# Weight residuals one step later in each half of a transform, first loads on two queues, and table sums moved behind an up projection

**Trace summary.** The page is one execution under the profiler, slowest core; times in us unless marked ns, Lnnn a source line. Parts: engine busy times, 40 slices in busy tenths (PEclk is TensorE's granted clock), DMA queues, the critical chain, the costliest instruction groups (busy, mean ns, idle before and its releaser), DMA issues. The chain is left out here.

```text
span 2747.2 us, 63062 instructions
## 1 busy us (share of the span) xinstructions
PE 2667.2 (97%) x22942; PEld 2421.1 (88%) x22942; DVE 1283.3 (47%) x3887; ACT 1169.8 (43%) x2479; POOL 643.5 (23%) x645
## 2 busy tenths in 40 slices
PE   6989899999999999999999999999999999999998
PEld 5878788999999999999999899999999999999997
DVE  8999875444444444444444443233332333333332
ACT  3656655444434444444444333333333333334333
POOL 2467574111111111111111111111111111111111
PEclk9989899999999999999999999999999999999999
DMA  8688655655545363625443143662613413163320
GB/s 283 200 243 262 209 184 195 220 204 189 194 163 183 113 234 100 213 86 188 159 152 130 41 144 97 240 219 67 233 48 104 174 49 136 63 234 120 101 79 30
DMA packets 253656, 431.57 MB, mean 157 GB/s; under 512 B 41742, under 2 KB 193059, under 8 KB 238628
## 3 DMA queue, kind: packets, MB, share of 16 engines
q1 hardware_dynamic: 225028, 351.62, 39.0%
q0 software_dynamic: 28320, 75.94, 7.6%
HBM read 768.41 MB, written 133.29 MB: 328 GB/s over the span
## 5 line engine op out<-in xcount | busy, mean ns | idle before, releaser
L1303 DVE SCALAR_TENSOR_TENSOR hT_low<-vbank,hT_high 128x512 bf16<-128x512 f32 (+1 forms) x412 | 276.7, 672 | 1133.6 <-ACT hT_high L1419 1133.6
L1449 ACT ACTIVATE yr<-rbank,meta 128x264 f32<-128x264 f32 (+1 forms) x206 | 98.3, 477 | 762.8 <-PE midbank L1504 740.1
L1281 POOL DMA_INDIRECT records<-yr,idx x199 | 193.6, 973 | 950.0 <-DVE idx L1361 820.2
L1281 POOL DMA_INDIRECT out<-yr,idx x199 | 193.5, 972 | 931.1 <-ACT yr L1449 888.7
L1303 DVE SCALAR_TENSOR_TENSOR hT_low<-rbank,hT_high 128x512 bf16<-128x512 f32 (+1 forms) x412 | 277.4, 673 | 235.8 <-ACT hT_high L1419 235.8
L1502 PE MATMUL rbank<-down_high,hT_low 128*128 128x264 bf16 (+1 forms) x1648 | 385.5, 279 | 0.0
L1504 PE MATMUL rbank<-down_low,hT_high 128*128 128x264 bf16 (+1 forms) x1648 | 382.0, 272 | 0.0
L1481 PE MATMUL vbank<-xT_low,up_high 128*128 128x256 bf16 (+1 forms) x1648 | 379.0, 273 | 0.0
L1481 PE MATMUL rbank<-xT_low,up_high 128*128 128x256 bf16 (+1 forms) x1648 | 376.5, 272 | 0.0
L1483 PE MATMUL vbank<-xT_top,up_low 128*128 128x256 bf16 (+1 forms) x1648 | 374.0, 270 | 0.0
L1483 PE MATMUL rbank<-xT_top,up_low 128*128 128x256 bf16 (+1 forms) x1648 | 371.7, 269 | 0.0
(11 more groups left out here) (233 smaller groups left out, 4395.9 us busy)
## 6 DMA issues: line engine op xcount, KB each, us to landing
up_high<-w_high SPq DMA_DIRECT2D x206, 1024.0 KB
down_high<-w_high SPq DMA_DIRECT2D x103, 1056.0 KB
up_low<-w_low SPq DMA_DIRECT2D x206, 512.0 KB
down_high<-w_high SPq DMA_DIRECT2D x103, 1024.0 KB
down_low<-w_low SPq DMA_DIRECT2D x103, 528.0 KB
down_low<-w_low SPq DMA_DIRECT2D x103, 512.0 KB
xt<-records SPq DMA_DIRECT2D x192, 258.0 KB, 3.0
raw<-in_weights SPq DMA_DIRECT2D x66, 249.0 KB, 3.0
```

The costliest lines, as they stand in the source:

```text
L1281: pool.indirect_dma_start(target, bass.IndirectOffsetOnAxis(idx[:, u % 4, s:s + 1], 0), yr[:, u % 4, s, lead:lead + width], None, bounds_c ...
L1303: nc.vector.scalar_tensor_tensor(hT_low[:, u % 2, 2 * i:2 * i + 2, 0:w], hbank[i][:].rearrange("p (c t) -> p c t", c=2)[:, :, 0:w], 0.0, h ...
L1449: y = nc.scalar.activation(yr[:, u % 4, s, 0:step_w], ybank[s][:, 0:step_w], ACT.Copy, scale=meta[:, u % 4, s, 0:1])
```

**Starting point.**

- median of 3 runs: 2745.0 us (2742.3 to 2748.01)
- profiled execution: 2749.2 us, span 2747.2 us
- busy, share of the span: PE 97%, DVE 47%, ACT 43%, POOL 23%
- 200 to 250 us (transform): PE 45.09, DVE 47.27, ACT 32.32 of 50 us
- 300 to 350 us (transform): PE 45.09, DVE 44.45, ACT 31.29 of 50 us
- 450 to 500 us (experts): PE 48.55, DVE 25.19, ACT 20.48 of 50 us

**Task.**

```python
X = np.fft.fft(np.fft.fft(x, axis=1), axis=2).real      # x: 8 x 3072 x 256
# layer 1 on 24576 rows, 8 experts, 256 -> 1024 -> 256
logits = normalized(X) @ normalized(expert_emb).T / tau
e = argmax(logits); gate = softmax(logits)[e]
out = gate * (relu(X @ w1[e]) @ w2[e])
# layer 2: the same on out, with logits = out @ w_gate and its own w1, w2
```

**Patch.** In each half the first three residuals stand one step later: the first goes from ahead of the planes' sums to behind `f` and `g`, the second from there to behind the step-16 planes, the third from there to behind the last planes, where the fourth already was. SyncE issues the first half of x first, then two raw pieces, then the transform's matrix `fm`, and the small constants, the full matrix, the gate and the triangle are issued by ScalarE. VectorE's row constants, which stood between the first two halves, are done inside the second, behind its fourth operation. Three of the four table sums go from the end of a tile's turn to the next turn, behind its up projection.

```diff
+            act.dma_start(ident[:], ident_in).then_inc(const_in, 16)      # transform_scalar, at its start;
+            act.dma_start(emb8[:], emb).then_inc(const_in, 16)            # these stood in transform_sync
+            act.dma_start(tau8[:], tau.to_broadcast([E, 1])).then_inc(const_in, 16)
+            for c in range(2):
+                act.dma_start(full[:, c, :, :], fullmat[c * P:(c + 1) * P, :, :]).then_inc(full_in, 16)
+            act.dma_start(wg8[:], w_gate.rearrange("o (e d) -> (o e) d", e=E)).then_inc(wg_in, 16)
+            act.dma_start(tri_f[:], tri_in).then_inc(rest_in, 16)
...
             load(0, x[0, :, :])
-            for n in range(RAWS):
+            for n in range(2):
+                load_raw(n)
+            sp.dma_start(fm[:], fmat).then_inc(fm_in, 16)
+            for n in range(2, 4):
                 load_raw(n)
             load(1, x[0, :, :])
-            sp.dma_start(fm[:], fmat).then_inc(fm_in, 16)
+            for n in range(4, RAWS):
+                load_raw(n)
...
                 between(6)
-                low_part(batch, 4 * h)
                 dve.wait_ge(planes_used[h], batch + 1)
...
                 add(nc.vector.tensor_tensor(g, b_[1], b_[3], ALU.add))
-                low_part(batch, 4 * h + 1)
+                low_part(batch, 4 * h)
                 dve.wait_ge(butterfly, prior + 10)
...
-                low_part(batch, 4 * h + 2)
+                low_part(batch, 4 * h + 1)
                 dve.wait_ge(butterfly, prior + 16)
...
+                low_part(batch, 4 * h + 2)
                 low_part(batch, 4 * h + 3)
...
             butterflies(0, 0, 0)
-            dve.wait_ge(rest_in, 16 * 6)
-            nc.vector.tensor_copy(tri_bf[:], tri_f[:]).then_inc(prep_v, 1)
...
-            butterflies(1, 0, BF)
+            def row_constants():
+                dve.wait_ge(rest_in, 16 * 6)
+                nc.vector.tensor_copy(tri_bf[:], tri_f[:]).then_inc(prep_v, 1)
...
+            def between_first(n):
+                if n == 4:
+                    row_constants()
+            butterflies(1, 0, BF, between_first)
...
                 if u + 1 < U:
                     up(pe, u + 1)
+                if u == 2:
+                    sum_steps(pe, 0, 1)
+                if u == LATEST + 2:
+                    sum_steps(pe, 1, 0)
+                if u == NT + 1:
+                    sum_steps(pe, 1, 1)
                 if 1 <= u <= NT:
                     tile_ranks(pe, u - 1)
                 if u + 2 < U:
                     turn_x(pe, u + 2)
                 down(pe, u)
-                if u == 1:
-                    sum_steps(pe, 0, 1)
-                if u == LATEST + 1:
-                    sum_steps(pe, 1, 0)
-                if u == NT:
-                    sum_steps(pe, 1, 1)
```

More of the change, by code:

```diff
@@ L446, in load @@
                         b += n
-            sp.dma_start(ident[:], ident_in).then_inc(const_in, 16)
-            sp.dma_start(emb8[:], emb).then_inc(const_in, 16)
-            sp.dma_start(tau8[:], tau.to_broadcast([E, 1])).then_inc(const_in, 16)
             load(0, x[0, :, :])
-            for c in range(2):
-                sp.dma_start(full[:, c, :, :], fullmat[c * P:(c + 1) * P, :, :]).then_inc(full_in, 16)
-            sp.dma_start(tri_f[:], tri_in).then_inc(rest_in, 16)
-            for n in range(RAWS):
+            for n in range(2):
+                load_raw(n)
+            sp.dma_start(fm[:], fmat).then_inc(fm_in, 16)
+            for n in range(2, 4):
                 load_raw(n)
             load(1, x[0, :, :])
-            sp.dma_start(fm[:], fmat).then_inc(fm_in, 16)
+            for n in range(4, RAWS):
+                load_raw(n)
             for c in range(2):
@@ L464, in transform_sync @@
             sp.dma_start(iota16[:], iota_in.to_broadcast([SEGS, iota_in.shape[1]])).then_inc(rest_in, 16)
-            sp.dma_start(wg8[:], w_gate.rearrange("o (e d) -> (o e) d", e=E)).then_inc(wg_in, 16)
             for b in range(B):
@@ L743, in transform_vector @@
             butterflies(0, 0, 0)
-            dve.wait_ge(rest_in, 16 * 6)
-            nc.vector.tensor_copy(tri_bf[:], tri_f[:]).then_inc(prep_v, 1)
[L746 to L754, removed]
-            butterflies(1, 0, BF)
+            def row_constants():
+                dve.wait_ge(rest_in, 16 * 6)
+                nc.vector.tensor_copy(tri_bf[:], tri_f[:]).then_inc(prep_v, 1)
+                dve.wait_ge(prep_t, 2)
+                nc.vector.tensor_copy(rowm[:, :, :, HALF + 1:NCOL],
+                                      midbank[:, 64:64 + 4 * E].rearrange("p (c s e) -> p c s e", c=2, s=2)).then_inc(prep_v, 1)
+                nc.vector.tensor_copy(wg[:], midbank[:, 128:128 + 2 * E].rearrange("p (c e) -> p c e", e=E)).then_inc(wg_turned, 1)
+                dve.wait_ge(init_g, 5 + E)
+                nc.vector.tensor_copy(fills[1][:], start_rows[:])
+                nc.vector.tensor_copy(fill[:], start_rows[:]).then_inc(prep_v, 1)
+                dve.wait_ge(prep_v, 8)
+                dve.sem_inc(ab_used, 1)
+            def between_first(n):
+                if n == 4:
+                    row_constants()
+            butterflies(1, 0, BF, between_first)
             def finish(b):
```

**Predicted.** VectorE was taken to set the transform's pace, TensorE that of the experts. Terms of 12.5, 0.7, 1.8 and 5.0 us sum to 20 us, so 2725 us was predicted, range 2717 to 2734.

**After the run.** The edit saved 0.94% of the run time.

The changed kernel takes 2720.05 us (median of 4 runs, 2717.14 to 2723.68), the kernel before 2746.51 us beside it: a ratio of 0.9906, 95% interval 0.9888 to 0.9924, so 26.5 us less. The profiled execution took 2723.68 us, its span is 2721.9 us.

A forecast was written before the change was run, and what follows sets the result against it.

The forecast's parts named there:

- main term: VectorE, transform: the second half's first residual stops waiting for ScalarE's rounded piece in seven batches, about 12.5 us saved.
- two large terms: The 12.5 us of VectorE's waits for rounded pieces in the transform, and the 5.0 us of TensorE's waits for table steps.
- a third: Start of the transform: waits for table row loads leave VectorE's path and first x lands sooner, 1.5 to 2 us.
- The residuals: VectorE, transform: 12.5 us of waits for rounded pieces vanish, plus 0.7 us for planes that come earlier; 13.2 us.
- planes one residual earlier: Transform: the planes TensorE waits for come 0.69 us earlier, which counts fully once, at the end: 0.7 us.
- The first loads: Kernel start: row load waits leave VectorE's path, 0.7 us, and first x may land about 1 us sooner; counted 1.8 us.
- count nothing for that: First batch: TensorE's 13.8 us wait for the gate load goes, but VectorE bounds that batch, so 0 us was counted.
- The table sums: Experts: table sums put behind an up projection find their steps ready, saving TensorE 5.0 us of waits.
- The rival, ScalarE stalled by bunched residuals: Transform: piece buffers return late and ScalarE stalls 2.6 us in each of 14 halves, 36 us; time 2761 us, chance 0.02.

**Why the prediction was right, and which of its terms were mis-sized.**

The forecast was 2725 us, 20 us less; measured were 2720.05 us, 26.5 less. The mechanism of its main term is shown. That the sum came so close is in part luck: its two large terms were too small by about half, a third gave nothing, and together the measured parts gave 6 us less than they gave alone.

**The main cause: one wait in VectorE's stream.** The forecast was that the first weight residual of each second half waits for its rounded piece about 1.8 us in every batch, that VectorE sets the pace of the transform, and that the wait vanishes when the residual stands some 4 us later. That is shown. Moving this residual alone, with all other work in its order, took the kernel from 2748.78 to 2726.64 us (ratio 0.9914, interval 0.9898 to 0.9931); moving all the others and leaving this one gave 4.6 us (ratio 0.9983, interval 0.9973 to 0.9993). The wait, 12.7 us over the seven batches behind the first, is gone in every kernel in which the residual is moved, and the transform's last residual begins at 367 to 372 us there, at 383 to 392 where it is not.

**Why the piece was late: right in the main, with one part missing.** The prediction said that ScalarE has to take VectorE's routing results first. It does: in ScalarE's order the exponential of those results and a copy for TensorE stand ahead of the rounding, and VectorE asks for the piece as soon as the results are written. In the first of the seven batches of the kernel before, ScalarE waited for them:

```profile
82.41 0.36 DVE L730 TENSOR_TENSOR shifted<-shifted,top 128x192 f32<-128x192 f32 x1
82.81 0.36 ACT L953 ACTIVATE expd<-shifted 128x192 f32<-128x192 f32 x1 [1.28 <-DVE shifted L730]
...
84.20 0.69 DVE L593 TENSOR_TENSOR low<-raw,high 128x512 bf16<-128x512 f32 x1 [1.43 <-ACT high L949]
```

In the six others the results were there first, and ScalarE's own work held the exponential up, as its timeline in the last batch shows:

```profile
375.53 0.57 ACT L1001 ACTIVATE vt<-vbank 128x512 f32<-128x512 f32 x1
376.12 1.28 ACT L953 ACT_TABLE_LOAD   x1
377.41 0.36 ACT L953 ACTIVATE expd<-shifted 128x192 f32<-128x192 f32 x1
377.68 0.58 ACT L1001 ACTIVATE vt<-vbank 128x512 f32<-128x512 f32 x1
378.16 0.62 ACT L949 ACTIVATE high<-raw 128x512 fp32r<-128x512 f32 x1
```

The load of the exponential's table ended at 377.40 us, 0.42 us after VectorE had written the results (376.62 and 0.36 us). The piece came at 378.78, and the residual began at 378.81. With the load ahead, the six waits are 1.45 to 2.08 us instead of 1.43. So, as an estimate from these rows, 1.43 us of each wait, 10 of the 12.7, are the path from the results to the piece, and the part that the prediction left out, the table load, adds the other 2.7. The Trainium skill, "ScalarE: Activation LUTs", section "What ACT_TABLE_LOAD costs", gives 1283 ns for such a load; the trace agrees with 1.28 us. The Trainium skill adds in that section a drain of about 1380 ns at each switch. The trace doesn't agree there: no idle time of that size stands beside the load, which begins 0.02 us after the activation ahead of it ended. The prediction also misread a row: the operation that the residual now follows begins 3.8 us after the residual used to begin and ends 4.3 us after it, and 3.8 was taken for its end. Either is more than any of the waits.

**The residuals were sized too low: 13.2 us forecast, 23 measured.** With all residuals moved and nothing else the time fell by 23.1 us (interval 19 to 28). The step that failed is that only the waits for the piece would go and that planes one residual earlier count once, 0.7 us. In the traces the transform ends 17.1 us earlier on average over four kernels with the move and four without it (369.8 against 386.9); 12.8 of that are the waits for the piece, some 3 more VectorE's waits for rows, ranks and scatters, which average 6.3 us without the move and 3.4 with it. Why these fall is not shown, and they vary by several us between executions of the same transform code (7.9 and 3.6 us in two), so no single pair of traces gives their share. Most of the rest of the 23 us lies in executions that no trace shows: the profiled ones took 2729.68 us with all residuals moved and 2731.87 with the one, 19.3 and 17.1 us less by their spans, and the other three of each kernel 2725.2 to 2725.76 and 2724.15 to 2727.64. What made those faster stays open.

**The first loads were sized too high: 1.8 us forecast, none measured** (ratio 0.9998 with the loads alone, interval 0.9987 to 1.0008). The step that failed is that the first x would land about 1 us sooner. It landed later. VectorE's first butterfly, which waited last for x in the kernel before and the kernel after, began at 9.73 us instead of 9.00, although SyncE began to issue that half of x at 0.76 us instead of 1.95:

```profile
9.00 1.23 DVE L607 TENSOR_TENSOR tsum<-xin 128x1024 f32<-128x1024 f32 x1 [2.63 <-DMA xin<-in_x]
...
9.73 1.22 DVE L604 TENSOR_TENSOR tsum<-xin 128x1024 f32<-128x1024 f32 x1 [0.51 <-DMA xin<-in_x]
```

Up to that moment the DMA engines had moved about 2.6 MB, against 1.9 MB before (263 GB/s over 9.73 us, 211 over 9.00); that x shared them with what was issued behind it and on ScalarE's queue is the likely reason, and no run tests it. The embedding's norm, which VectorE does ahead of its first butterfly, came later too, and its last operation ended at 9.22 us, so that VectorE would have gained nothing even if x had landed sooner: the norm starts on ScalarE, which now issues seven loads before its first instruction, so that its table load begins at 3.83 us instead of 0.76 and VectorE's first reciprocal at 5.76 instead of 2.91. Taking the row constants out from between the halves wins the 0.7 us back; the second half begins at 27.87 us instead of 28.81. TensorE's first transform came 3.8 us earlier (24.37 instead of 28.13 us), and it was right to count nothing for that: in its next stretch TensorE waited for VectorE's planes again, 3.0 us.

**The table sums were sized at half: 5.0 us forecast, 10 measured** (moved alone: ratio 0.9962, so 6.6 to 14.3 us by its interval). The step that failed is that only TensorE's wait was counted. In the kernel before, the two long waits for the steps, 2.28 and 2.51 us, are followed by matmuls at a lower granted clock: 0.64 on average over the 9.6 us from the first sum on, where 1.00 stands ahead of it, and 0.72 over the 6 us from the second on. The first of these tiles took 17.7 us, 12.2 with the sum moved. The Trainium skill, "TensorE: Matmul & The Clock Gate", section "What's actually happening", says that half rate (1.2 of 2.4 GHz) is the default and that activity releases it; a clock that falls behind a wait and comes back agrees with that. But it didn't fall each time: with the same 2.28 us of waiting, the kernel with all residuals moved but the first of the second half kept 1.00 and lost only 2.4 us on that tile.

**The rival, ScalarE stalled by bunched residuals, came true in part and cost nothing visible.** It was priced at 36 us, by 2.6 us in each of 14 halves, a figure for which it named no row. ScalarE does wait now for stored pieces, which it never did before; its waits in the kernel after, 0 to 440 us:

```profile
ACT high L958 <- DMA w_low<-low: 13.6, 12, 2.2
...
ACT high L958 <- DMA raw<-in_weights: 9.7, 2, 7.1
```

Its wait for TensorE's first transform, which stood at 56.9 us from 40 to 390 us of the kernel before, is 33.9 us from 40 to 372 us of the kernel after, which suggests that the stalls lie where ScalarE used to be idle. They were twelve waits, 2.2 us at the longest. TensorE's new 3.4 us of waits for ScalarE don't stand behind them but behind three of ScalarE's waits for VectorE's rows (3.75, 2.06 and 2.15 us).

**What stays open.** Residuals alone (23.1 us) and sums alone (9.8 us by the medians) add up to 33, together they gave 27.5 and with the loads 26.5. In the profiled execution of the change 5.8 us of the transform's gain were lost at the first up projection (20.95 us ahead, then 15.1), which waited 3.26 us for its weights and ran at a clock of 0.68 behind it. But the kernel with residuals and sums, and no new loads, did not show that wait (0.29 us, for ScalarE) and was not faster beyond its interval. The intervals (21 to 34 us for the two together) hold the plain sum as well, so an overlap is neither shown nor excluded.

**What to carry to other kernels.**

An engine that sets the pace with 89 to 95% busy time still has gaps, and a short wait that returns in every batch is worth its full length there: look up what released it, and move the waiting operation behind work that doesn't wait. Test such a reading by moving that one operation alone, and its complement; here the two gave 22 and 5 us. Where TensorE is the bound, look at the granted clock behind a wait of it before you price the wait: here 2.3 us of waiting cost 2.4 to 5.5 us, depending on whether the clock fell behind it; and look at what else stands on an engine before loads are put on its queue, and at what else moves beside a load that is issued first.

**What the runs showed of the hardware that was not expected.**

The last batch's gate weights and second transform, the same instructions in all eight kernels, took 13.2, 14.8 or 16.5 us from the transform's own table sum to the first transposition of x. The granted clock over about this stretch was 1.00 in the change (13.2 us), 0.89 in the kernel before (14.8) and 0.79 with residuals alone (16.5).

No wait stands right ahead of these falls. With residuals alone the clock was 1.00 up to 378 us and 0.50 from 380 to 384, with TensorE busy all that time by its records; what it had done since 376.8 us were the gate weights' 34 matmuls of eight columns each. In the kernel before it fell in the same way, at about 403 us, and in the change it didn't fall behind the same 34 matmuls. Why it fell in some executions and not in others is not shown.

This alone moves the start of the experts by up to 3.3 us. Whether it decides if their first weights come in time is not settled: the kernel that took 13.2 us here waited 3.26 us for them, those that took 14.8 us up to 1.75 and those with 16.5 up to 1.23.
